# Moving tiles at other addresses modulo 512 bytes than the weights

## The diff under test

The tiles that move through TensorE (v, y1, g) get byte offsets of their own behind the layout's multiples of 512, another one for each tile and, for g, for each of its four slots; g_hi and g_lo become lists of four tiles. Some offsets are made by beginning a tile a few elements late. aT moves from its own place into the space of y2_sb. What is computed, and in which order, stays the same.

```diff
@@ -110,25 +110,28 @@
         w2o_hi = in_arena("w2o_hi", [P, HT, C], F32R, 4 * WBYTES)
         w2o_lo = in_arena("w2o_lo", [P, HT, C], F32R, 5 * WBYTES)
 
-        BLK = -(-CT * TB * 4 // 32) * 32
-        in_late = region("late", 5 * BLK)
+        BLK = CT * TB * 4
+        V_HI, V_LO, Y1_HI, Y1_LO, Y2 = 0, BLK + 32, 2 * BLK + 64, 3 * BLK + 128, 4 * BLK + 128
+        in_late = region("late", Y2 + BLK)
         wi_raw = in_late("wi_raw", [P, CT, F], F32, 0)
         wi_lo = in_late("wi_lo", [P, CT, F], F32R, 0)
-        v_hi = in_late("v_hi", [P, CT, TB], F32R, 0)
-        v_lo = in_late("v_lo", [P, CT, TB], F32R, BLK)
-        y1_hi = in_late("y1_hi", [P, CT, TB], F32R, 2 * BLK)
-        y1_lo = in_late("y1_lo", [P, CT, TB], F32R, 3 * BLK)
-        y2_sb = in_late("y2_sb", [P, CT, TB], F32, 4 * BLK)
+        v_hi = in_late("v_hi", [P, CT * TB + 4], F32R, V_HI)[:, 4:].rearrange("p (k n) -> p k n", k=CT)
+        v_lo = in_late("v_lo", [P, CT, TB], F32R, V_LO)
+        y1_hi = in_late("y1_hi", [P, CT, TB], F32R, Y1_HI)
+        y1_lo = in_late("y1_lo", [P, CT, TB], F32R, Y1_LO)
+        y2_sb = in_late("y2_sb", [P, CT, TB], F32, Y2)
 
         SQBYTES = SQ * 2 * C * 4
-        GBYTES = -(-GB * TB * 4 // 32) * 32
-        UBYTES = -(-UB * TB * 4 // 32) * 32
-        in_tiles = region("tiles", max(3 * SQBYTES, 2 * GBYTES + UBYTES))
+        TBYTES = TB * 4
+        G_HI = [n * (TBYTES + 512) + past for n, past in enumerate((192, 256, 320, 0))]
+        G_LO = [(GB + n) * (TBYTES + 512) + past for n, past in enumerate((384, 448, 0, 288))]
+        U0 = 2 * GB * (TBYTES + 512)
+        in_tiles = region("tiles", U0 + UB * TBYTES)
         sq = in_tiles("sq", [P, 2, SQ, 2, C], F32, 0)
         acc = in_tiles("acc", [P, SQ, 2, C], F32, 2 * SQBYTES)
-        g_hi = in_tiles("g_hi", [P, GB, TB], F32R, 0)
-        g_lo = in_tiles("g_lo", [P, GB, TB], F32R, GBYTES)
-        u = in_tiles("u", [P, UB, TB], F32, 2 * GBYTES)
+        g_hi = [in_tiles(f"g_hi{n}", [P, TB + past], F32R, byte)[:, past:] for n, (byte, past) in enumerate(zip(G_HI, (0, 0, 0, 2)))]
+        g_lo = [in_tiles(f"g_lo{n}", [P, TB + past], F32R, byte)[:, past:] for n, (byte, past) in enumerate(zip(G_LO, (0, 0, 6, 0)))]
+        u = in_tiles("u", [P, UB, TB], F32, U0)
         v_raw = sb("v_raw", [P, CT, TB], F32)
         v0_hi = sb("v0_hi", [P, CT, TB], F32R)
         v0_lo = sb("v0_lo", [P, CT, TB], F32R)
@@ -142,8 +145,8 @@
         s_sb = sb("s_sb", [P, CT, C], F32)
         top = sb("top", [P, CT], F32)
         row = sb("row", [P, CT], F32)
-        aT_hi = sb("aT_hi", [P, CT, CT, P], F32R)
-        aT_lo = sb("aT_lo", [P, CT, CT, P], F32R)
+        aT_hi = in_late("aT_hi", [P, CT, CT, P], F32R, Y2)
+        aT_lo = in_late("aT_lo", [P, CT, CT, P], F32R, Y2 + BLK // 2)
         warm = sb("warm", [P, 1], F32)
 
 
@@ -439,7 +442,7 @@
                 for m in range(CT):
                     cols = slice(m * P, (m + 1) * P)
                     last = three_passes(ps[:, bank + m, 0:w], hi[:, ht, cols], lo[:, ht, cols],
-                                        g_hi[:, t % GB, 0:w], g_lo[:, t % GB, 0:w], ht == 0, ht == HT - 1)
+                                        g_hi[t % GB][:, 0:w], g_lo[t % GB][:, 0:w], ht == 0, ht == HT - 1)
                     if t == NT - 1 and m == 0:
                         last.then_inc(first_half_done, 1)
                 last.then_inc(g_used, 1)
@@ -538,7 +541,7 @@
                 act.wait_ge(g_ready, at(t + 1, i))
                 if t >= GB:
                     act.wait_ge(g_used, at(t - GB + 1, i))
-                nc.scalar.activation(g_hi[:, t % GB, 0:w], u[:, t % UB, 0:w], ACT.Copy).then_inc(g_hi_ready, 1)
+                nc.scalar.activation(g_hi[t % GB][:, 0:w], u[:, t % UB, 0:w], ACT.Copy).then_inc(g_hi_ready, 1)
 
             def step(t, i=None):
                 if t + 1 < NT:
@@ -664,7 +667,7 @@
             def low_part(t, i):
                 w = cols_of(tile_at(t)[1], i)
                 dve.wait_ge(g_hi_ready, at(t + 1, i))
-                low(g_lo[:, t % GB, 0:w], u[:, t % UB, 0:w], g_hi[:, t % GB, 0:w]).then_inc(g_split, 1)
+                low(g_lo[t % GB][:, 0:w], u[:, t % UB, 0:w], g_hi[t % GB][:, 0:w]).then_inc(g_split, 1)
 
             def step(t, i=None):
                 if t + 1 < NT:
```

## The program it belongs to

```python
qn = q / (np.linalg.norm(q, axis=1, keepdims=True) + 1e-06)
kn = k / (np.linalg.norm(k, axis=1, keepdims=True) + 1e-06)
s = kn.transpose(0, 2, 1) @ qn / tau
s = s - s.max(-1, keepdims=True)
a = np.exp(s)
a /= a.sum(-1, keepdims=True) + 1e-09
x = v @ a                                     # tokens x 256

h = x @ w_in                                  # first MLP, 256 -> 2048 -> 256
x = (h * np.clip(h + 3.0, 0.0, 6.0) / 6.0) @ w_out

h = x @ w2_in                                 # second MLP, 256 -> 2048 -> 256
r = np.maximum(h, 0.0)
return (r * r) @ w2_out
```

## Baseline

| what | before |
| --- | --- |
| median of three runs | 1094.55 us |
| profiled execution | 1096.76 us, span 1095.0 us |
| TensorE (PE) busy | 1085.6 us, 99% |
| VectorE (DVE) busy | 575.7 us, 53% |
| ScalarE (ACT) busy | 505.0 us, 46% |
| matmuls | 4874 |
| TensorE clock granted, mean | 0.998 of full speed |

### Its profile

One profiled execution on the slowest core, in us unless ns is written; L12 is line 12 of the kernel. 1 busy time (PEld: TensorE's weight loads), 2 busy tenths in 40 slices (PEclk: granted clock), 3 DMA queues, 4 the chain that ended last, 5 costly groups with the idle time before them and its releaser, 6 DMA issues.

```text
span 1095.0 us, 13452 instructions
## 1 busy us (share of the span) xinstructions
PE 1085.6 (99%) x4874; PEld 911.0 (83%) x4874; DVE 575.7 (53%) x846; ACT 505.0 (46%) x865; POOL 0.8 (0%) x7
## 2 busy tenths in 40 slices
PE   8999999999999999999999999999999999999998
PEld 7888788888888888888888888888888888889888
DVE  6797454554545545545545545454554554554544
ACT  6676444444444444444444444444444444444443
POOL 0000000000000000000000000000000000000000
PEclk9999999999999999999999999999999999999999
DMA  9741000100100010010010010010000001000000
GB/s 359 264 136 58 0 1 1 40 1 0 38 0 0 0 38 0 0 38 0 0 38 0 0 38 0 0 38 0 0 23 16 0 0 34 1 1 20 1 1 34
DMA packets 13526, 33.33 MB, mean 30 GB/s; under 512 B 1216, under 2 KB 5824, under 8 KB 13504
## 3 DMA queue, kind: packets, MB, share of 16 engines
q1 hardware_dynamic: 13504, 33.04, 8.5%
HBM read 26.87 MB, written 6.16 MB: 30 GB/s over the span
## 4 chain that ended last, share of the span: by engine, by line
PE 98%; DMA 1%; DVE 1%; ACT 0%; SPq 0%; issue 0%
PE ps L383 32%; PE ps L385 32%; PE ps L384 31%; PE ps L363 3%; DMA k_sb<-in_k 1%; DVE norms L602 0%; DVE y_lo L635 0%; ACT y_hi L502 0%; DVE s_sb L607 0%; DVE top L610 0%; SPq L269 0%; ACT s_sb L486 0%; DVE v_raw L684 0%; DVE aT_lo L572 0%; PE ps L357 0%
## 5 line engine op out<-in xcount | busy, mean ns | idle before, releaser
L530 ACT ACTIVATE u<-ps 128x512 f32<-128x512 f32 (+1 forms) x384 | 226.3, 589 | 559.8 <-PE ps L385 559.8
L659 DVE SCALAR_TENSOR_TENSOR u<-ps,u 128x512 f32<-128x512 f32 (+1 forms) x192 | 130.7, 681 | 253.3 <-ACT u L530 253.3
L572 DVE TENSOR_TENSOR g_lo<-u,g_hi 128x512 fp32r<-128x512 f32 (+1 forms) x384 | 258.1, 672 | 8.4 <-ACT g_hi L541 8.2
L657 DVE SCALAR_TENSOR_TENSOR u<-u,ps 128x512 f32<-128x512 f32 (+1 forms) x192 | 129.9, 677 | 227.4 <-ACT u L530 227.4
L541 ACT ACTIVATE g_hi<-u 128x512 fp32r<-128x512 f32 (+1 forms) x384 | 236.1, 615 | 0.2 <-DVE u L659 0.2
L383 PE MATMUL ps<-g_hi,wo_hi 128*128 128x512 f32 (+1 forms) x384 | 147.7, 385 | 1.1 <-DVE y_lo L635 1.1
L385 PE MATMUL ps<-g_hi,w2o_lo 128*128 128x512 f32 (+1 forms) x384 | 147.8, 385 | 0.0
L384 PE MATMUL ps<-g_lo,w2o_hi 128*128 128x512 f32 (+1 forms) x384 | 147.7, 385 | 0.0
L384 PE MATMUL ps<-v_lo,aw_hi 128*128 128x512 f32 (+1 forms) x384 | 147.6, 384 | 0.0
L384 PE MATMUL ps<-g_lo,wo_hi 128*128 128x512 f32 (+1 forms) x384 | 147.6, 384 | 0.0
L383 PE MATMUL ps<-v_hi,aw_hi 128*128 128x512 f32 (+1 forms) x384 | 147.6, 384 | 0.0
(11 more groups left out here) (81 smaller groups left out, 839.8 us busy)
## 6 DMA issues: line engine op xcount, KB each, us to landing
v_raw<-in_v SPq DMA_DIRECT2D x11, 512.0 KB, 3.7
out_y<-y_sb SPq DMA_DIRECT2D x11, 512.0 KB, 2.8
q_sb<-in_q SPq DMA_DIRECT2D x10, 512.0 KB, 11.2
k_sb<-in_k SPq DMA_DIRECT2D x10, 512.0 KB, 12.9
w_raw<-in_w_out SPq DMA_DIRECT2D x8, 512.0 KB, 6.4
wi_raw<-in_w_in SPq DMA_DIRECT2D x4, 512.0 KB, 13.5
w_raw<-in_w_in SPq DMA_DIRECT2D x4, 512.0 KB, 4.3
q_sb<-in_q SPq DMA_DIRECT2D x2, 256.0 KB, 8.4
```

Of the source, the lines that this page charges most:

```text
L530: nc.scalar.activation(u[:, f % UB, 0:w], ps[:, H0 + f % HB, 0:w], ACT.Relu, bias=3.0 if kind == "A" else 0.0).then_inc(u_ready, 1)
L572: return nc.vector.tensor_tensor(out_, in_, hi.bitcast(F32), ALU.subtract)
L657: ins = nc.vector.scalar_tensor_tensor(out=r, in0=r, scalar=6.0, in1=h, op0=ALU.min, op1=ALU.mult)
L659: ins = nc.vector.scalar_tensor_tensor(out=r, in0=h, scalar=0.0, in1=r, op0=ALU.max, op1=ALU.mult)
```

## Timing with the edit

Run time went up by 2.3%.

The changed kernel takes 1120.9 us (median of 4 runs, 1118.21 to 1121.5) against 1094.62 us; the ratio is 1.023, with a 95% interval of 1.0218 to 1.0242. It is 26.3 us slower, outside the predicted range of 1090 to 1109 us. Nearly 2 us of that are no effect of the change: in some executions of either kernel the clock is granted at its lower level, 1.2 GHz, for 3.4 us from about 10 us on, which makes them 2 us longer (mean granted clock 0.998 instead of 1.000), and after the change three of four are so, before it by their times one of four. Like with like, the loss is 24 to 25 us: 1118.2 against about 1094.5 us, and 1121.1 against about 1096.5.

What follows compares the result with a forecast made beforehand. TensorE was taken to bound the kernel everywhere the change acts; at most 0.3 us removed at aT's new place and likeliest nothing added (11 us in the bad case) gave 1095.0 us, range 1090.0 to 1109.0.

Steps and rivals of the forecast that it cites:

- only the pace from matmul to matmul: TensorE, 200 to 1000 us: busy without a gap, so only matmul pace, 226.2 ns each before, can move the end.
- the one pair of tiles that was already at different residues: aT with wi, from 63.61 us: 233.3 ns a matmul against 227.8 for v with aw; taken to speak against a gain.
- the weights' own misalignment: aT's pair: weights' misalignment may cost the 6 ns, leaving moving tiles at odd offsets free or paying part; no own chance.
- added, likeliest nothing: Moving tiles at their new offsets: likeliest no time added to the kernel.
- The guess of 64 bytes as the unit: v and a third of g's reads: tiles at offsets not multiples of 64 bytes might pay 6 ns too.
- The term for the bad case: v and a third of g's reads, about 1,900 matmuls, pay 6 ns: 11 us; slower by over 0.2% had chance 0.32.
- the attention matrix's new place: aT's 48 matmuls: moving aT removes at most 48 x 6 ns = 0.3 us.
- The strongest way to the other side: Some 4,600 matmuls lose half of the 14 ns: 32 us earlier, 1062 us; faster by over 0.2% had chance 0.22.
- the 14 ns over the columns' time: Each matmul: 512 columns take 212 ns at 0.413 ns a column, leaving about 14 ns as a fixed price.

Runs made afterwards that it cites:

- bare matmuls: Kernels computing nothing of the reference, only issuing rows of matmuls at chosen offsets of weights and moving tile; 128 x 512 fp32r took 226.7 ns at offset 0, 234.3 at 160 bytes.
- another bare kernel: Second kernel of only matmul rows, varying columns of weights, columns moved, alternation, read steps and bf16; 512 columns at 132 bytes took 236.1 ns, 240.0 in the first.

## Review

### Why the prediction was wrong

Step by step:

- That only the pace from matmul to matmul could move the end was right. TensorE waits for the same 5 to 6 us as before. 5.8 ns more on each of 4224 matmuls of 512 columns is 24.5 us; the times differ by 26.3 us, of which about 2 belong to the clock at the start of most executions after.
- **The step that failed** is the conclusion from the one pair of tiles that was already at different residues. The prediction read that the attention matrix's pair took 6 ns more a matmul, used it only as evidence against a gain, put the cost down to the weights' own misalignment, and held that moving tiles were likeliest free ("added, likeliest nothing"). Every matmul on tokens of 512 columns then took 232.5 ns instead of 226.7. The measured pair already showed the effect of the change: a distance between the weights and the moving tile that is no multiple of 256 bytes. The main cause of the loss is that distance. With the changed kernel's own distances rounded to multiples of 256 and all else kept it took 1094.73 us, the time of the kernel before; with every moving tile at one distance of 160 bytes in the kernel before, 1127.23 us; at 256 bytes, 1095.11 us.
- The weights' own misalignment, the rival explanation that was preferred, is no cause at multiples of 32 bytes: with everything shifted by 160 bytes the kernel took 1095.0 us, and bare matmuls with both at 32, 64, 160 or 384 bytes took 226.7 to 226.9 ns. Bare matmuls showed a part of it only for starts off a multiple of 32 bytes (236.7 ns with both at 4 bytes, 226.7 at 32). The guess of 64 bytes as the unit had nothing under it: y1_hi, 64 bytes away, costs as well (228.8 ns in a bare row).
- The term for the bad case, 6 ns on 1,900 matmuls, 11 us, was right in its price and wrong in its number: it was 5.8 ns on 4224. By bare rows at each tile's own distance, weighted by how often it is read, a matmul should take 231.4 ns, 4.7 more than 226.7, which makes 20 us. The rest is in keeping with the after-effect: in bare rows of 24 with the weights, the tile or both displaced at one place, 2 to 12 intervals were slow. With the offsets of v and y1 alone the kernel took 1116.7 us, 22 more than before, with those of g alone 1114.3, 20 more; added together that is far above the 26 us of the whole.
- That the attention matrix's new place would save 0.3 us failed too: at its new distance, 128 bytes from w_in's tile, nine matmuls still took 2.08 us, against 2.10. With 96 bytes laid ahead of it in the kernel before, which makes its distance a multiple of 256 (it was 160), they took 2.04, and then the 0.3 us are there.
- The strongest way to the other side, that the 14 ns over the columns' time (13.3 by the starts) were a collision that different residues would lift, is not what happens here: at 512 columns none of 128 distances was under 226.65 ns in fp32r. For another shape part of it can be lifted: at 256 columns a distance of 160 bytes took 117.2 ns and distance 0 120.0.

What the mechanism is: shown is that the start of the weights against the start of the moving tile, modulo 256 bytes, decides whether fp32r matmuls of 128 by 512 keep the pace of 226.7 ns, for starts at multiples of 32 bytes. That it acts while the next weights are loaded is supported by the timing in the bare rows: at 160 bytes, displacing one matmul's weights slowed the interval before it (237 ns) and displacing one tile its own (234 ns); at 64 bytes the weights slowed nothing before their own interval (236 ns), which does not fit. The Trainium skill, in "TensorE: Matmul & The Clock Gate", Step-by-step: what each phase is for, says of TensorE's two SBUF read ports that "Loading the next tile's weights doesn't steal SBUF read bandwidth from the running matmul." For fp32r the rows here speak against it, if the load is what slows the stream (234.3 ns at 160 bytes, 226.7 at 0); for bf16, 215.8 ns at distances of 0, 32, 64 and 160 bytes and 216.2 at 132, they agree or nearly so. That the two reads meet in parts of SBUF that repeat every 256 bytes would fit and is only argued. It does not explain all: the rows with fewer weight columns were not faster in proportion, and a tile displaced together with the weights loaded beside it was disturbed too. Why one rhythm (226.67 ns) locks in and others wander stays open.

### What to carry to other kernels

In a kernel bound by fp32r matmuls of 128 by 512, put weights and moving tiles at starts that are equal modulo 256 bytes, and at multiples of 32 bytes; small tiles of 4 and 8 bytes allotted between large ones can break this unseen, as they did for the attention matrix here (160 bytes off), and the whole layout is worth printing. Such a cost shows in no wait and no busy share, only in the number of matmuls in a stretch of time (884 or 862 in 200 us) and in uneven starts; where one stage of a trace already has the property that a change will give to all, its pace is the forecast. Half the displaced tiles do not cost half: with either half put back, about four fifths of the loss stayed.

### What the runs showed of the hardware

- For fp32r matmuls of 128 x 512, each with new weights, the price of a distance repeats with 256 bytes, to 0.1 ns in a scan of 128 distances, and lies between 1 and 13 ns on 226.7; 132 bytes is a worst case of that scan (240.0 ns, though 236.1 in another bare kernel), 60 bytes the best of the others (227.7).
- fp32r matmuls with new weights each carry 13.3 ns over N/2.4 GHz at 384 and 512 columns at the best distance found (173.3 and 226.7 ns), bf16 2.5 ns (215.8 at 512). The Trainium skill, in "TensorE: Matmul & The Clock Gate", Back-to-back issue gap, gives N/2.4 + 2.5 for the gap of an isolated matmul at full clock; the bf16 row, a stream with new weights each, agrees with it, and no fp32r row here reaches it.
- The best distance depends on the shape: at 448 moved columns 160 bytes gave 200.0 ns and 0 gave 202.7; at 256 moved columns 117.2 and 120.0; at 64 columns of weights 226.7 and 229.8.
- The same distance and shape can run at two paces: 384 columns at 160 bytes took 173.4 ns in one bare kernel and 176.6 in another.
- In rows of 24 matmuls with one place displaced, 2 to 12 intervals were slow; with a displacement of 256 bytes, none.
- Weights read with a step of 8 elements took 246.7 ns a matmul, with step 2 233.3.
- The bare row predicts the full kernel where all tiles have one distance: 234.3 ns at 160 bytes in both, with VectorE and ScalarE writing to SBUF in one and idle in the other.
